# A group of three units on TensorE: its half-height products put first, and the convolution and its transfers moved up within a tile

**Trace summary.** The page is one execution under the profiler, slowest core; times in us unless marked ns, Lnnn a source line. Parts: engine busy times, 40 slices in busy tenths (PEclk is TensorE's granted clock), DMA queues, the critical chain, the costliest instruction groups (busy, mean ns, idle before and its releaser), DMA issues.

```text
span 1314.3 us, 19931 instructions
## 1 busy us (share of the span) xinstructions
PE 1306.5 (99%) x5864; PEld 1006.2 (77%) x5864; DVE 1034.1 (79%) x1545; ACT 579.8 (44%) x958; POOL 0.7 (0%) x6
## 2 busy tenths in 40 slices
PE   9999999999999999999999999999999999999998
PEld 8888777777777777777777777777777777777776
DVE  8898778778887778877788877887777888777844
ACT  5534344444543535444354444444444454353443
POOL 0000000000000000000000000000000000000000
PEclk9999999999999999999999999999999999999999
DMA  6111122211222112222112222112221122211110
GB/s 188 68 50 35 21 61 54 57 22 42 55 54 60 46 18 51 53 61 49 24 46 50 61 52 53 17 46 60 54 55 17 47 57 54 49 43 26 16 29 20
DMA packets 219103, 63.19 MB, mean 48 GB/s; under 512 B 208720, under 2 KB 213712, under 8 KB 219080
## 3 DMA queue, kind: packets, MB, share of 16 engines
q1 hardware_dynamic: 185332, 58.62, 18.9%
q10 hardware_dynamic: 33748, 4.31, 2.0%
HBM read 38.84 MB, written 12.58 MB: 39 GB/s over the span
## 4 chain that ended last, share of the span: by engine, by line
PE 87%; DVE 1%; ACT 1%; ACTq 0%; issue 0%; DVEq 0%
PE y_ps L1006 31%; PE up_ps L953 23%; PE y_ps L953 16%; PE turn_ps L953 8%; PE up_ps L1059 6%; PE y_ps L1059 2%; DVE hid L707 0%; ACTq L477 0%; ACT h_hi L489 0%; ACT sig L484 0%; PE y_ps L1061 0%; PE turn_ps L1061 0%; DVE h_lo L711 0%; DVE acc L268 0%; PE up_ps L1105 0%
## 5 line engine op out<-in xcount | busy, mean ns | idle before, releaser
L489 ACT CAST h_hi<-hid 128x512 fp32r<-128x512 f32 x384 | 238.7, 621 | 475.7 <-DVE hid L707 475.6
L1006 PE MATMUL y_ps<-h_hi,w_parts 128*128 128x512 f32 x1152 | 338.5, 402 | 0.6 <-DVE h_lo L711 0.6
L711 DVE TENSOR_TENSOR h_lo<-hid,h_hi 128x512 fp32r<-128x512 f32 x384 | 263.9, 687 | 42.8 <-ACT h_hi L489 36.8
L1006 PEld LDWEIGHTS y_ps<-h_hi,w_parts 128*128 128x128 f32 x1152 | 207.0, 188 | 82.0 <-issue 42.3
L484 ACT ACTIVATE sig<-up_ps 128x512 f32<-128x512 f32 x268 | 159.5, 595 | 234.3 <-PE up_ps L1059 122.4
L707 DVE TENSOR_TENSOR hid<-up_ps,sig 128x512 f32<-128x512 f32 x152 | 104.8, 689 | 170.5 <-ACT sig L484 165.7
L1006 PE MATMUL y_ps<-h_lo,w_parts 128*128 128x512 f32 x768 | 237.9, 391 | 0.0
L268 DVE TENSOR_TENSOR tap_x<-x_in,taps 128x768 f32<-128x768 f32 (+1 forms) x192 | 181.1, 945 | 0.3 <-DMA x_in<-in_x_dram 0.2
L1006 PEld LDWEIGHTS y_ps<-h_lo,w_parts 128*128 128x128 f32 x768 | 144.2, 188 | 31.5
L953 PE MATMUL up_ps<-a_hi,w_hi 128*128 128x512 f32 x420 | 164.8, 392 | 0.9 <-DVE a_rem L681 0.5
L953 PE MATMUL up_ps<-a_rem,w_hi 128*128 128x512 f32 x420 | 163.6, 389 | 0.0
(11 more groups left out here) (111 smaller groups left out, 1560.5 us busy)
## 6 DMA issues: line engine op xcount, KB each, us to landing
x_in<-in_x_dram SPq DMA_DIRECT2D x30, 960.0 KB, 4.8
out_dram<-back_main SPq DMA_DIRECT2D x496, 16.0 KB, 1.7
turned_main<-flip_main SPq DMA_DIRECT2D x464, 16.0 KB, 1.9
out_dram<-back_rem SPq DMA_DIRECT2D x248, 16.0 KB, 1.4
turned_rem<-flip_rem ACTq DMA_DIRECT2D x232, 16.0 KB, 1.9
gen<-in_weight_gen_dram SPq DMA_DIRECT2D x15, 224.0 KB, 4.7
w_raw<-in_moe_w_out_dram SPq DMA_DIRECT2D x2, 576.0 KB, 6.3
x_in<-in_x_dram SPq DMA_DIRECT2D x2, 384.0 KB, 4.7
```

Of the source, the lines that this page charges most:

```text
L489: act.copy(h_hi[k % HB][:], hid[k % 2][:]).then_inc(h_hi_done, 1)
L711: dve.tensor_tensor(h_lo[k % HB][:], hid[k % 2][:], h_hi[k % HB][:].bitcast(F32), ALU.subtract).then_inc(h_lo_done, 1)
L1006: mm = pe.matmul(y_of(pair, i, rem), w2_parts[:, j, part], h[:], start=(j == 0 and h is hi and part != 1), stop=(j == FC - 1 and h is lo))
```

**Timings so far.**

- time, median of 3: 1316.3 us
- profiled execution, time / span: 1316.07 / 1314.3 us
- TensorE matmuls: 1306.5 us, 99%
- TensorE weight loads: 1006.2 us, 77%
- VectorE: 1034.1 us, 79%
- ScalarE: 579.8 us, 44%
- granted TensorE clock: 1.0
- DMA, turned_rem: 232 issues from ScalarE's queue, 1.9 us to landing
- DMA, turned_main: 464 issues from SyncE's queue, 1.9 us to landing

**Computes.**

```
w = softmax(weight_gen, axis=-1)                        # [B, S, 8, 7]
y[b, s, h, :] = sum_k w[b, s, h, k] * xpad[b, s + k, h, :]   # causal, 24 columns a head
x2 = y.reshape(16384, 192)
out = (sigmoid(x2 @ w_gate) * (x2 @ w_val)) @ w_out     # 192 -> 1536 -> 192
```

**Change tried.** In a group, the three pairs now come first and open the banks (start), each behind the waits for its two banks; the full products follow unit by unit, and the last of each closes the bank and signals. The transfers of turned_rem are issued by SyncE behind those of turned_main and no longer by ScalarE. The transposes (flip) move from unit 4 of a tile to unit 2, the softmax steps from units 5 and 6 to 3 and 4, maximum and less from 6 and 7 to 3 and 4, and the first convolution steps of the tile after from unit 7 to unit 4. The place of y_back (Y_EARLY) stays.

```diff
--- before.py
+++ after.py
@@ -52,7 +52,7 @@
     REM_DMAS = (P // BLK) * (REM // BLK)
     TILE_STORED = 16 * (MAIN_DMAS + REM_DMAS)
     TURN_FIRST = FC - 2
-    FLIP_AT, FLIP_AT_SECOND = 4, 5
+    FLIP_AT, FLIP_AT_SECOND = 2, 5
     PARTS_AT = 8
     EXP_AT = 3
     EXP_AT_FIRST = FC
@@ -386,6 +386,12 @@
                         sp.dma_start(turned_main[c * BLK:(c + 1) * BLK].rearrange("p (b q j) -> p b q j", b=TI, j=BLK)[:, :, q],
                                      flip_main[q * BLK:(q + 1) * BLK].rearrange("p (b c j) -> p b c j", b=TI, j=BLK)[:, :, c])\
                             .then_inc(main_landed, 16)
+                sp.wait_ge(flip_done, 2 * n + 2)
+                for q in range(P // BLK):
+                    for c in range(REM // BLK):
+                        sp.dma_start(turned_rem[c * BLK:(c + 1) * BLK].rearrange("p (b q j) -> p b q j", b=TI, j=BLK)[:, :, q],
+                                     flip_rem[q * BLK:(q + 1) * BLK].rearrange("p (b c j) -> p b c j", b=TI, j=BLK)[:, :, c])\
+                            .then_inc(rem_landed, 16)
 
             def pair_steps(pair):
 
@@ -468,15 +474,6 @@
                         rows = slice(low * REM, (low + 1) * REM)
                         act.copy(swapped(a_rem[i][rows, :], low),
                                  bank[rows, 0:N // 2].rearrange("p (m n) -> p m n", m=2)).then_inc(a_hi_done, 1)
-
-            def shuffle_rem(pair, i, q):
-
-                act.wait_ge(a_lo_done, APARTS * (2 * pair + i))
-                act.wait_ge(flip_done, 2 * dma_tile(pair, i) + 2)
-                for c in range(REM // BLK):
-                    act.dma_start(turned_rem[c * BLK:(c + 1) * BLK].rearrange("p (b q j) -> p b q j", b=TI, j=BLK)[:, :, q],
-                                  flip_rem[q * BLK:(q + 1) * BLK].rearrange("p (b c j) -> p b c j", b=TI, j=BLK)[:, :, c])\
-                        .then_inc(rem_landed, 16)
 
             def sigmoid(pair, s, k):
 
@@ -556,11 +553,6 @@
                     for i in range(0 if first else 2):
                         if i == 1 and last:
                             continue
-                        flip_at = FLIP_AT if grouped(pair, i) else FLIP_AT_SECOND
-                        for n in range(2):
-                            if k == FC * i + flip_at + 1 + n:
-                                for q in range(2 * n, 2 * n + 2):
-                                    shuffle_rem(pair + i, 1 - i, q)
                         for half in range(2):
                             if k == FC * i + (PARTS_AT if grouped(pair, i) else turn_at(pair, half)):
                                 a_parts_hi(pair + i, 1 - i, half)
@@ -777,7 +769,8 @@
 
             FIRST_FILL = [("w2", 0, 0), ("w1", 2, 2), ("w1", 3, 3), ("w1", 5, 4), ("w2", 6, 1), ("w1", 8, 5)]
 
-            STEADY_LATE, STEADY_EARLY = [0] * 7 + [1, 2, 2, 2, 2], [2, 0, 1, 2]
+            STEADY_LATE, STEADY_EARLY = [0, 0, 0, 0, 1, 2, 1, 1, 1, 1, 1, 2], [2, 0, 2]
+            SECOND_LATE = [0] * 7 + [2] * 5
             Y_EARLY = {1: (0, 1), 3: (2,)}
             LATE = sum(STEADY_LATE)
             FIRST_LATE, SECOND_EARLY = [0] * 10 + [2, 2], [2, 2, 2, 2, 2]
@@ -834,15 +827,15 @@
                     yield "flip", 0
                     yield "flip", 1
                 if i == 0 and there(1):
-                    for step in {5: (0, 1), 6: (2, 3)}.get(j, ()):
+                    for step in ({3: (0, 1), 4: (2, 3)} if grouped(pair, i) else {5: (0, 1), 6: (2, 3)}).get(j, ()):
                         yield "softmax", step
                 if i == 1 and there(2):
-                    if j == 6:
+                    if j == 3:
                         yield "maximum", pair + 2
-                    if j == 7:
+                    if j == 4:
                         yield "less", pair + 2
                 if there(1):
-                    for n in placed(STEADY_LATE, j):
+                    for n in placed(STEADY_LATE if grouped(pair, i) else SECOND_LATE, j):
                         yield "conv after", n
 
             def tiles(pair, last):
@@ -1052,14 +1045,21 @@
                 if units[0] % FC == 0:
                     pe.wait_ge(a_lo_done, APARTS * (2 * pair + i + 1))
                 for k in units:
+                    s = 2 * FC * pair + k
+                    cols = slice(k % FC * P, (k % FC + 1) * P)
+                    pe.wait_ge(sig_done, s - GROUP + 1)
+                    pe.matmul(gate_ps(pair, k), w1_lo[0:REM, 1, 0, cols], a_rem[i][0:REM], start=True, stop=False,
+                              tile_position=(0, 0))
+                    pe.wait_ge(hid_done, s - GROUP + 1)
+                    pe.matmul(val_ps(pair, k), w1_lo[REM:P, 1, 1, cols], a_val[i][REM:P], start=True, stop=False,
+                              tile_position=(REM, 0))
+                for k in units:
                     for g in range(2):
-                        up_half(pair, 2 * FC * pair + k, i, k, g, range(4))
-                for k in units:
-                    cols = slice(k % FC * P, (k % FC + 1) * P)
-                    pe.matmul(gate_ps(pair, k), w1_lo[0:REM, 1, 0, cols], a_rem[i][0:REM], start=False, stop=True,
-                              tile_position=(0, 0)).then_inc(gate_done, 1)
-                    pe.matmul(val_ps(pair, k), w1_lo[REM:P, 1, 1, cols], a_val[i][REM:P], start=False, stop=True,
-                              tile_position=(REM, 0)).then_inc(val_done, 1)
+                        cols = slice(k % FC * P, (k % FC + 1) * P)
+                        for part, rows, a in ((w1_hi, 0, a_hi), (w1_lo, 0, a_hi), (w1_hi, 0, a_lo), (w1_hi, 1, a_rem)):
+                            mm = pe.matmul(gate_ps(pair, k) if g == 0 else val_ps(pair, k), part[:, rows, g, cols], a[i][:],
+                                           start=False, stop=(rows == 1))
+                        mm.then_inc(gate_done if g == 0 else val_done, 1)
 
             def down_group(pair, n):
 
```

**After the run.** The edit cost 7.3% of the run time.

The changed kernel takes 1412.6 us (median of 4 runs, 1409.8 to 1415.3) against 1316.2 before: a ratio of 1.073, with a 95% interval of 1.0717 to 1.0747. The forecast was 1369 us, between 1350 and 1385: the direction was right and the loss too small by 44 us.

A forecast was written before the change was run, and what follows sets the result against it. The prediction took TensorE, busy for 99% of the span, to bound the kernel. It summed 1316.3 us before, plus 65 of stalls in second groups, less 12 of small waits, to 1369 us, with 1350 to 1385 as the range.

The forecast's parts named there:

- The main cause: Second group of a tile: third value pair needs hid 0.6 us after the start; VectorE's y transpose delays it to about 676.1.
- The size of the stall: TensorE, second groups: stands 2.3 us in each of the 28 tiles from the fifth on, 65 us together.
- the silent step that a stall costs only its own length: TensorE, second groups: 65 us of standing entered the sum as 65 us, with no term for the clock.
- The sentence that hid should be ready in time in the other groups: Groups other than a tile's second: hid should be ready in time, so the sum has no stall for them.
- The forecast gain of 12 us from the small waits: TensorE's weight loads wait 13.0 us for hid, 4.0 for sig; earlier VectorE work gains 10 to 13 us, 12 in the sum.
- Waits between the pairs: TensorE, between the pairs now first in a group: a little more time may come from waits there; no size given.

**Why the prediction was right in direction and too small.**

**The main cause was forecast, and holds.** The change makes the third value pair of a group need hid of the last unit of the group before 0.57 us after the group's start, not some 4.5 us after it. In the second group of a tile VectorE can't have that hid: ahead of it in its order stands the transpose of the previous tile's y, which needs the down products that end the first group. In one such group of the changed kernel VectorE waited 3.43 us for those products, and hid of unit 2 began 2.0 us after the group's start. With that return of y (y_back) moved behind that hid, on VectorE and ScalarE, and nothing else changed, the kernel took 1315.25 us in place of 1412.6: the place of y_back is worth 97 us, the whole loss. With the pairs in front alone, and all other work as before, it took 1419.75; with the moved convolution, softmax, transposes and transfers alone, and the pairs at the end of the group, 1311.2.

**The size of the stall was right.** The forecast was 2.3 us in each of 28 tiles, 65 us. An undisturbed group takes 9.955 us from its start to that of the next, and the second groups that ran at the full clock took 2.2 to 2.3 us more; 28 times 2.28 is 64 us.

**What failed was the silent step that a stall costs only its own length.** In 16 of the 28 second groups some eight products after the stall started 0.43 us apart in place of 0.23; in the 4 us around them in one such group the granted clock was 0.57, most of it at 1.2 in place of 2.4 GHz. This added 1.6 us each, 25 us (89.4 us lost in the second groups, less 64), and five third groups were halved too, 8 us more. Nothing in the page's waits shows it; the mean granted clock (0.974) does. With ten products put into the stall, so that TensorE did not stand, the second groups took 2.37 us more and none of the 28 was halved: the clock fell because TensorE stood.

**The sentence that hid should be ready in time in the other groups was wrong for 13 of 84.** In the first tile of a pair, ScalarE runs the softmax's exp with a table load on either side (1.28, 0.58 and 1.28 us) right after its work on unit 2. After the late second group this held sig and hid of unit 3 by 1.6 us, and the third group lost 0.2 to 0.3 us, or 1.9 where the second group had not been halved; 15 us without the clock. With exp moved to another tile that loss went (22.5 us to 0.2), but the time stayed at 1411.0, since exp held a group at its new place and more second groups were halved. It takes VectorE's moved work as well: exp stood at the same place before the change, where the third groups lost 0.1 us in all, and with the moved work alone, the pairs at the end, they lost 8.0.

**The forecast gain of 12 us from the small waits came true for the waits that it named, but does not show.** Those waits did go from the first and fourth groups (12.1 us to 0.1). Even with the pairs at the end, the moved work gained only 5 us, since it brought the third groups their 8.0. The account of the changed kernel: 64 us of stall, 33 of clock in 21 groups, 15 in third groups, 112 together, less the 12 of before, is 100, against 99.2 measured between the two profiled executions. The forecast had 65 less 12.

**Waits between the pairs, feared as a small extra cost, cost nothing to be seen:** with y_back later, a group with its pairs in front took 9.96 us, as with the pairs at the end. Nor did the pairs in front gain anything: the best kernel with them (y_back later and exp in another tile) took 1312.1 us, and the moved work without them 1311.2.

**What to carry to other kernels.**

When an operation is moved forward on the busy engine, ask which buffers it now needs sooner, and walk the in-order queue of the engine that frees them: a harmless job between two units becomes the bound as soon as it itself waits for the end of the stage before. Price a stall of TensorE by its length and, beside that, by what the granted clock does after it; the group periods show both, the waits only the first. And a wait elsewhere that looks like the next target may be feeding on the slack of the first: take the terms away one by one and count again.

**What the runs showed of the hardware.**

A delay of TensorE of some 2.3 us, in which it stood in two pieces with a half-height product between them, was enough to bring the granted clock from 2.4 to 1.2 GHz for some eight products, and it did so in 16 of 28 equal stalls of one execution, 24 of 28 and 22 of 28 in two other kernels. A stall in one piece that cost 1.9 us did it in five of seven third groups; 13 stalls of 0.7 to 1.0 us, in the kernel with y_back later, never did. What decides between equal stalls was not shown. The times of the changed kernel scatter by 5.5 us, and the mean granted clock goes with them (0.976 at 1409.8 us, 0.974 at 1415.3); but two other kernels with more halved groups scatter by only 0.6 and 1.4 us, so why this one scatters stays open.

The halved products started 0.427 us apart (238.93 to 241.49 for six steps in the group shown). The Trainium skill (TensorE: Matmul & The Clock Gate, section "Wait — 56ns, not 53.3ns?") gives 426.7 ns for 512 columns at 1.2 GHz, and the trace agrees. For the upper level the same section gives 215.7 ns; here full products started 227 ns apart, and the measurement decides.

A slowed TensorE can hide a second wait: in first tiles of a pair, after a halved second group the third group lost 0.2 to 0.3 us, and after one at full clock 1.9. Removing the half clock by filling the stall therefore gave back 13.5 us and not 26.
